# Rounding turns by an integer conversion, and a pair's whole chain in the step of its product

## The diff under test

Layer 1 only. ScalarE adds 0.25 turns and writes the sum to a 32-bit integer view of the tile, and the conversion rounds it; VectorE computes (integer - 0.25) - h, and one sine of -2 pi times that is the cosine, without Abs. The sine and the product of pair c+3 now stand in step c (before, those of pair c+2 did), and the two late steps of a tile, in which the order differed, are gone. All eight g_hi of a tile are made on ScalarE, in step c for pair c+2 (before, two on ScalarE for pair c+1 and six on VectorE for pair c+2). The mixes of the next tile but one are spread 2, 3, 2, 3, 2, 2 over steps 3 to 8, before 3, 3, 2, 2, 3, 1.

```diff
--- before.py
+++ after.py
@@ -22,6 +22,7 @@
 
 F32 = mybir.dt.float32
 F32R = mybir.dt.float32r
+I32 = mybir.dt.int32
 ALU = mybir.AluOpType
 ACT = mybir.ActivationFunctionType
 AX_X = mybir.AxisListType.X
@@ -29,7 +30,7 @@
 P = 128
 TOK = 512
 TWO_PI = 2.0 * math.pi
-ROUND = 1.5 * 2.0**23
+QUARTER = 0.25
 LEAD = 3
 G_BUFS = 4
 
@@ -62,7 +63,6 @@
         self.h_ready = sem(f"h_ready{n}")
         self.inner = sem(f"inner{n}")
         self.reduced = sem(f"reduced{n}")
-        self.folded = sem(f"folded{n}")
         self.func = sem(f"func{n}")
         self.g_ready = sem(f"g_ready{n}")
         self.g_hi_dve = sem(f"g_hi_dve{n}")
@@ -138,7 +138,7 @@
         acc_b = ps("acc_b", [P, TOK])
 
 
-        s1 = Signals(sem, 1, hi_on_act=(6, 7))
+        s1 = Signals(sem, 1, hi_on_act=tuple(range(PAIRS)))
         s2 = Signals(sem, 2, hi_on_act=(), earlier=s1)
         ident_zero, ident_ready = sem("ident_zero"), sem("ident_ready")
         taps_loaded, taps_step, taps_exp = sem("taps_loaded"), sem("taps_step"), sem("taps_exp")
@@ -188,7 +188,6 @@
 
         stages = [phase[:, 2, :], phase[:, 0, :], phase[:, 1, :], g[:, 0, :], g[:, 1, :], stage[:]]
         STAGE_ONLY = 5
-        G_PIECES = 5
         stage_of = [0, 1, 2, 3, 4] + [STAGE_ONLY] * (2 * PIECES - STAGE_ONLY)
 
         def stage_view(m):
@@ -433,14 +432,9 @@
         slot1, before1 = slot_plan(LEAD + 1)
         slot2, before2 = slot_plan(LEAD, 1)
         assert slot2[0] == (slot1[PAIRS - 1] + 1) % 3
-        mix_steps = {3: 3, 4: 3, 5: 2, 6: 2, 7: 3, 8: 1}
+        mix_steps = {3: 2, 4: 3, 5: 2, 6: 3, 7: 2, 8: 2}
         assert sum(mix_steps.values()) == MIX
         EARLY_MIX = -(-MIX // (LEAD + 1))
-
-        def is_late(c):
-
-
-            return c >= 1 and (c + LEAD) % PAIRS in (LEAD + 2, LEAD + 3)
 
         def turn_input(pe, i, t):
 
@@ -468,13 +462,11 @@
                     pe.wait_ge(x_taken, 2 * TAKES)
                 if c == 0:
                     pe.wait_ge(w_lo, EARLY_PIECES)
-                if is_late(c):
-                    second_product(pe, s1, layers[0], i, c)
                 if pair_exists(i, c + LEAD):
                     t = (c + LEAD) // PAIRS
                     first_product(pe, s1, layers[0], slot1, before1, i, c + LEAD, x_taken,
                                   tiles(i, t + 3, TAKES) if tile_exists(i, t + 2) else None)
-                if c >= 0 and pair_exists(i, c) and not is_late(c):
+                if c >= 0 and pair_exists(i, c):
                     second_product(pe, s1, layers[0], i, c)
                 t, k = body(c)
                 if c >= 1 and k == 1 and tile_exists(i, t + 2):
@@ -538,25 +530,16 @@
                     return
                 n = slot1[c % PAIRS]
                 act.wait_ge(s1.h_ready, pairs(i, c + 1))
-                act.activation(phase[:, n, :], slots[n][:],
-                               ACT.Identity, bias=ROUND).then_inc(s1.inner, 1)
-
-            def fold(i, c):
+                act.activation(phase[:, n, :].bitcast(I32), slots[n][:],
+                               ACT.Identity, bias=QUARTER).then_inc(s1.inner, 1)
+
+            def cosine(i, c):
 
                 if not pair_exists(i, c):
                     return
                 n = slot1[c % PAIRS]
                 act.wait_ge(s1.reduced, pairs(i, c + 1))
-                act.activation(phase[:, n, :], phase[:, n, :], ACT.Abs).then_inc(s1.folded, 1)
-
-            def cosine(i, c):
-
-                if not pair_exists(i, c):
-                    return
-                n = slot1[c % PAIRS]
-                act.wait_ge(s1.folded, pairs(i, c + 1))
-                act.activation(phase[:, n, :], phase[:, n, :], ACT.Sin,
-                               bias=math.pi / 2, scale=-TWO_PI).then_inc(s1.func, 1)
+                act.activation(phase[:, n, :], phase[:, n, :], ACT.Sin, scale=-TWO_PI).then_inc(s1.func, 1)
 
             def step(i, c):
                 t, k = body(c)
@@ -564,13 +547,9 @@
                     act.wait_ge(w_lo, EARLY_PIECES)
                 if c >= 1 and k == PAIRS:
                     take_output(act, i, t)
-                if not is_late(c):
-                    round_turns(i, c + LEAD)
-                fold(i, c + 2)
-                g_hi_on_act(act, s1, i, c + 1)
-                cosine(i, c + 2)
-                if is_late(c):
-                    round_turns(i, c + LEAD)
+                round_turns(i, c + LEAD)
+                g_hi_on_act(act, s1, i, c + 2)
+                cosine(i, c + LEAD)
                 if c < 0:
                     hi_of_weights(EARLY_PIECES + c + LEAD)
                 if c >= 1 and k == PAIRS - 1 and piece_at(i, t, 0) is not None:
@@ -648,7 +627,7 @@
                     return
                 dve.wait_ge(s1.inner, pairs(i, c + 1))
                 n = slot1[c % PAIRS]
-                dve.scalar_tensor_tensor(phase[:, n, :], phase[:, n, :], ROUND, slots[n][:],
+                dve.scalar_tensor_tensor(phase[:, n, :], phase[:, n, :].bitcast(I32), QUARTER, slots[n][:],
                                          ALU.subtract, ALU.subtract).then_inc(s1.reduced, 1)
 
             def activation(i, c):
@@ -663,23 +642,18 @@
 
             def step(i, c):
                 t, k = body(c)
-                if c == 1 - LEAD:
-                    dve.wait_ge(w_lo, G_PIECES)
+                if c < 2 - LEAD:
+                    dve.wait_ge(w_lo, EARLY_PIECES + c + LEAD)
                 mixes = []
                 if c >= 1 and tile_exists(i, t + 2):
                     first = sum(n for at, n in mix_steps.items() if at < k)
                     mixes = list(range(first, first + mix_steps.get(k, 0)))
-                if not is_late(c):
-                    reduce_turns(i, c + LEAD)
-                activation(i, c + 2)
+                reduce_turns(i, c + LEAD)
+                activation(i, c + LEAD)
                 if c >= 1 and k == 2 and tile_exists(i, t + 1):
                     lo_part_b1(dve, i, t + 1)
                 for m in mixes:
                     mix(dve, i, t + 2, m)
-                if pair_exists(i, c + 2):
-                    g_hi_on_dve(dve, s1, i, c + 2)
-                if is_late(c):
-                    reduce_turns(i, c + LEAD)
                 if c < 0:
                     lo_of_weights(EARLY_PIECES + c + LEAD)
                 if c < 1:
```

## What the kernel has to compute

```python
# mix: softmax-weighted sum over 7 taps per head, causal
h = x @ w_in                 # layer 1: 192 -> 2048
g = h * np.cos(h)
x = g @ w_out                # 2048 -> 192
h = x @ w_in2                # layer 2
g = np.where(h > 0.0, h, np.exp(np.minimum(h, 0.0)) - 1.0)
out = g @ w_out2
```

## The kernel as it stood

| | |
|---|---|
| median of three runs | 2455.43 us |
| profiled execution, its time / its span | 2455.93 us / 2454.1 us |
| busy: TensorE, VectorE, ScalarE, GpSimd | 98%, 65%, 66%, 55% of the span |
| granted TensorE clock over the span | 0.996 of full speed |
| 60 to 1320 us: VectorE's product (L662) waiting for the sine (L558) | 206.1 us, 160 times |
| same: Abs (L550) waiting for VectorE (L651) | 122.2 us |
| same: matmuls' weight loads for a slot (L254) waiting for the product (L662) | 24.6 us, 31 times |
| same: g_hi cast on VectorE (L376) | 201 of 711 ns |
| same: g_hi on ScalarE (L383) / Abs (L550) | 64 of 1051 ns / 251 of 1055 ns |
| same: low-part subtractions on VectorE (L317, L319) | 31 of 907 ns and 31 of 455 ns |
| GpSimd's g_lo (L388), whole span | 512 of 2441 ns |

### One profiled run, no edit

One profiled execution on the slowest core, in us unless ns is written; L12 is line 12 of the kernel. 1 busy time (PEld: TensorE's weight loads), 2 busy tenths in 40 slices (PEclk: granted clock), 3 DMA queues, 4 the chain that ended last, 5 costly groups with the idle time before them and its releaser, 6 DMA issues.

```text
span 2454.1 us, 31338 instructions
## 1 busy us (share of the span) xinstructions
PE 2400.2 (98%) x10624; PEld 1963.6 (80%) x10624; DVE 1588.9 (65%) x1872; ACT 1620.2 (66%) x1970; POOL 1347.9 (55%) x589
## 2 busy tenths in 40 slices
PE   5999999999999999999999999999999999999999
PEld 4887787877878778787778888888888888888887
DVE  7888788887888888878764444444444444444443
ACT  5777787777877877878765555555555555555554
POOL 2555555555555555565565555555555555555554
PEclk9999999999999999999999999999999999999999
DMA  3010000000000001011101100101101101101100
GB/s 86 16 31 29 16 30 15 30 30 15 30 15 30 30 15 38 24 47 33 52 31 33 39 26 32 38 26 32 38 26 32 38 26 32 38 26 32 39 14 13
DMA packets 84607, 75.07 MB, mean 31 GB/s; under 512 B 26193, under 2 KB 63057, under 8 KB 84561
## 3 DMA queue, kind: packets, MB, share of 16 engines
q1 hardware_dynamic: 84561, 74.48, 9.9%
HBM read 45.10 MB, written 29.36 MB: 30 GB/s over the span
## 4 chain that ended last, share of the span: by engine, by line
PE 62%; ACT 12%; issue 11%; POOL 8%; DVE 6%; DMA 0%; SPq 0%; DVEq 0%; POOLq 0%; ACTq 0%
PE acc_a L273 18%; PE acc_b L279 12%; POOL g_lo L388 7%; PE slot L254 6%; PE slot L257 6%; PE slot L258 6%; PE slot L256 6%; PE slot L255 6%; ACT phase L550 5%; DVE phase L651 2%; ACT phase L558 2%; ACT phase L541 2%; DVE g_hi L376 2%; ACT g_hi L383 1%; ACT xa_hi L308 1%
## 5 line engine op out<-in xcount | busy, mean ns | idle before, releaser
L388 POOL TENSOR_TENSOR g_lo<-g,g_hi 128x1024 fp32r<-128x1024 f32 x512 | 1249.7, 2441 | 1076.9 <-DVE g_hi L376 862.2
L902 DVE SCALAR_TENSOR_TENSOR g<-phase,slot 128x1024 f32<-128x1024 f32 x256 | 312.6, 1221 | 616.7 <-ACT phase L873 598.6
L871 ACT ACTIVATE phase<-slot 128x1024 f32<-128x1024 f32 x256 | 263.4, 1029 | 497.1 <-PE slot L258 497.1
L662 DVE TENSOR_TENSOR g<-phase,slot 128x1024 f32<-128x1024 f32 x256 | 312.3, 1220 | 208.1 <-ACT phase L558 207.2
L254 PE MATMUL slot<-xa_hi,in_a_hi 128*128 128x512 f32 x1024 | 407.6, 398 | 24.5 <-DVE g L662 16.5
L257 PE MATMUL slot<-xb,in_b_hi 128*128 128x512 f32 x1024 | 401.2, 392 | 0.0
L256 PE MATMUL slot<-xa_hi,in_a_lo 128*128 128x512 f32 x1024 | 401.0, 392 | 0.0
L255 PE MATMUL slot<-xa_lo,in_a_hi 128*128 128x512 f32 x1024 | 400.9, 392 | 0.0
L258 PE MATMUL slot<-xb,in_b_lo 128*128 128x512 f32 x1024 | 400.7, 391 | 0.0
L550 ACT ACTIVATE phase<-phase 128x1024 f32<-128x1024 f32 x256 | 270.1, 1055 | 123.0 <-DVE phase L651 122.2
L541 ACT ACTIVATE phase<-slot 128x1024 f32<-128x1024 f32 x256 | 259.4, 1026 | 132.5 <-PE slot L258 130.9
(11 more groups left out here) (81 smaller groups left out, 2442.0 us busy)
## 6 DMA issues: line engine op xcount, KB each, us to landing
x_raw<-mid SPq DMA_DIRECT2D x64, 256.0 KB, 2.8
out<-out_t SPq DMA_DIRECT2D x32, 384.0 KB, 2.6
x_raw<-in_x SPq DMA_DIRECT2D x32, 256.0 KB, 2.8
mid<-y_a SPq DMA_DIRECT2D x32, 256.0 KB, 2.1
mid<-y_b SPq DMA_DIRECT2D x32, 256.0 KB, 2.2
x_t<-mid SPq DMA_DIRECT2D x64, 128.0 KB, 3.2
x_raw<-in_x SPq DMA_DIRECT2D x64, 64.0 KB, 2.5
stage<-in_moe_w_out SPq DMA_DIRECT2D x4, 512.0 KB, 4.2
```

The source lines that it names most:

```text
L388: pool.tensor_tensor(g_lo[:, c % G_BUFS, :], g[:, c % 2, :], g_hi[:, c % G_BUFS, :].bitcast(F32), ALU.subtract).then_inc(s.g_lo_ready, 1)
```

## Expected

TensorE was nearly the bound, but VectorE's chain would set the tile: 37.2 us plus about 1.3 us waiting makes 38.5, taken as 38.6 against 38.1. At 0.5 us for 32 tiles, 16 us more: 2471 us, range 2438 to 2500.

## Timing with the edit

The edit cost 0.88% of the run time.

The changed kernel takes 2476.36 us (median of four runs, 2476.13 to 2477.92) against 2455.48 us: a ratio of 1.0088, 95% interval 1.0071 to 1.0106. It is slower by 21 us, inside the forecast range and 5 us from the forecast time.

A forecast was written before the change was run, and what follows sets the result against it.

The forecast's parts named there:

- the wait for the own pair's sine, as a serial chain: Layer 1, VectorE: reduction, wait for the same pair's sine, then product take about 3.5 us a pair, 27.9 us a tile.
- VectorE's wait at about 1.3 us: Layer 1, once a tile: ScalarE makes the next tile's high parts before rounding, so VectorE waits about 1.3 us beyond its product.
- the ordinary tile: A layer 1 tile of eight pairs was to take 38.6 us, 0.5 us more for each of 32 tiles.
- the 38.1 of before: Layer 1 tile before the change: about 38.1 us for eight pairs, about 37.4 us without TensorE's gaps.
- VectorE's other work: VectorE's mixes, about 8 us a tile by starts, and two low-part subtractions, 1.4 us, beside the pairs' 27.9 us.
- the mixes by their starts: VectorE's mixes in a layer 1 tile: about 9.0 us by durations, about 8 by starts since they overlap.
- the two low-part subtractions: Two VectorE subtractions in each layer 1 tile, taken to add 1.4 us to its chain.
- the way to a faster kernel: Shorter mixes and hidden high parts hold VectorE at 37.5 us a tile, about 2437 us; chance of over 0.2% faster 0.28.
- at most some 21 us can be won: Layer 1: TensorE works 1279.35 of 1300 us, so removing its idle time could win at most some 21 us.

## Afterwards

### Why the prediction was right, and where it was wrong

**The main cause.** I had forecast 2471 us, slower by 16 us; the changed kernel takes 2476.4 us. The change puts a pair's reduction (VectorE), sine (ScalarE) and product (VectorE) into one step. VectorE works in order, so it stands still for the sine of its own pair, 1.13 us for each of 252 pairs, 285 us in all. With its other work VectorE then has no slack against TensorE, and whatever delays it delays everything. Leaving out the sine alone brought the changed kernel from 2476.4 to 2410.2 us. Making the integer rounding alone, with the sine and product one pair behind as before, gave 2413.2 us: the arithmetic saves 42 us, the rest of the change costs 63 us. Little of that is the roundings and the mixes that moved: with the sine one pair behind, moving six of eight roundings to ScalarE as well gave 2428.8 us, and with the new spread of the mixes too 2437.8 us, and of these 25 us some 18 are long tiles, one in four, which the changed kernel does not have. Leaving out the sine also takes 1.06 us a pair off ScalarE; that this load is not the cause is argued from its waits (201.3 us for the reduction, 115.9 us for TensorE), not tested. Of the 63 us (tile marks of the two traces), 9 are lost before the second tile, 18 in the 22 after it (37.76 against 36.96 us each), 38 in the last eight; these sum to 65 us, the difference of the profiled spans (2476.1 and 2411.5). In these marks a tile ends where ScalarE begins to copy its accumulator (y_a).

**Right: the wait for the own pair's sine, as a serial chain.** I had put one pair at 3.5 us of VectorE's time with the sine in it; in the timeline a reduction starts at 834.95 us, its product at 837.29 and the operation after it at 838.43, 3.48 us in all. I had also put VectorE's wait at about 1.3 us in the step where ScalarE makes the next tile's high parts before it rounds the next pair; the timeline shows 1.28 us. A second wait of 0.30 to 0.39 us, in the step where ScalarE copies the next input, I had left out.

**Wrong in size, and in sign: the ordinary tile.** I forecast 38.5 to 38.6 us, slower than the 38.1 of before, and this was to be the whole loss; it takes 37.76 us and is faster, by 9 us over 22 tiles. The term at fault is VectorE's other work. I took about 8 us for the mixes by their starts; they take 7.1 us (0.72, 1.72, 1.06, 1.46, 1.06 and 1.05 us in their steps). I took 1.4 us for the two low-part subtractions; they take 0.86 us. Both had been longer before, where GpSimd's work ran into them: a subtraction at 826.07 us took 0.95 us and ended 0.29 us after GpSimd's operation. This shortening I had named only as the way to a faster kernel.

**Missed: the late tiles.** I costed one steady tile and multiplied by 32. Four late tiles of layer 1 (27 to 30) take 44.5 to 45.0 us, not 37.76. In them GpSimd also makes layer 2's low weight parts and works without a gap from one g_lo to the next. VectorE's operations are held for 4.2 to 4.3 us, TensorE then stops 5.27 us for the copy of y_a and restarts at half clock (0.50 granted), which costs 2.2 us more on ten matmuls. Putting GpSimd's weight work in step 3 or 4 instead of 2 moved the hold to other VectorE operations, 4.2 us each time, and gave 2477.0 and 2485.4 us. Moving ScalarE's weight rounding away from y_a gave 2471.9 us, so it is a small part. In the kernel with the integer rounding alone and in the one without the sine, the same GpSimd work costs no tile anything (36.96 us): the hold needs a chain without slack to become time. That the held operations are what lengthens these tiles is read from the chain of work that ended last, on which they stand; no run took GpSimd's weight work out of the changed kernel.

**Missed: the start.** The copy of the second tile's accumulator starts 4.6 us later than before (3.3 and 3.5 us in the two variants with the weight work in step 3). TensorE's wait for VectorE's low part of the output weights is 12.9 us there and was 4.2 us; VectorE now has the whole chain of a pair before each weight part. Without the sine the copy starts at 119.6 us, 5.0 us before that of the kernel before, so the sine's wait is in this loss too; the weight parts I did not test alone.

**Wrong: "at most some 21 us can be won".** I had read this bound from TensorE's idle time in the profile, 1300 - 1279.35 us. The integer rounding alone won 42 us: tiles of 38.17 us fell to 36.96 us, 1.2 us each, where the idle time showed about 0.6 us. The ends of matmuls are modelled in the profile, so short stops can hide in longer matmuls: from 50 to 1350 us one matmul counts for 227.6 ns of busy time before (1279.35 us, 5621 matmuls) and for 223.0 ns with the integer rounding alone (1296.11 us, 5812). The pace of layer 2 in the same trace, 36.9 us between two tiles' accumulator copies, with no idle TensorE, would have been the better floor.

That the time came out 5 us from the forecast is luck, and it did not become slower in the place I had named: the ordinary tiles, on which the forecast rested, are 0.8 us shorter than I said and quicker than before, the late ones are 6 us longer than I said, and the loss comes from these and from the start.

### What to carry to other kernels

An in-order engine that waits for another engine's answer to its own last operation pays that wait every time, even if its busy share falls; keep one independent item between the question and the answer, and change arithmetic and order in separate runs, since here a gain of 42 us was hidden behind a loss of 63. Before costing a steady tile, list the tiles that are not steady (first, last, those that prepare the next stage), and ask what slack they have. For a floor under TensorE, use the pace of a stretch in which it never waits, not the idle time shown.

### What the hardware showed that I had not expected

VectorE operations that read and write only SBUF do not run beside GpSimd's tensor_tensor: a 64x256 subtraction goes from 0.42 to 2.57 us, two tensor_scalar mixes from 0.74 to 4.96 us, three mixes from 1.80 to 6.00 us. Each held operation ends 0.1 to 0.6 us after a GpSimd operation does. The reduction and the product, whose second input is a PSUM slot, keep their 1.22 us beside a working GpSimd. In the Trainium skill, SBUF — State Buffer, section "SBUF: two separate sides", says that VectorE and GpSimd share a pair of ports as an exclusive lock held for the whole instruction, and counts VectorE operations with two SBUF inputs among those that need it; the traces agree, and also for the one-input tensor_scalar, which that section counts when it runs in a two-port mode.

Writing the sum as integers on ScalarE (1025 ns against 1026) and reading them on VectorE (1218 against 1212) cost nothing. The granted clock fell to 0.50 after a stop of 5.3 us and was at 1.00 again in the window from 1048 us on; after the 0.5 us stops of the middle tiles it stayed at 1.00. In the two kernels with six roundings on ScalarE, VectorE stops for up to 4.6 us with no named reason at the start of each new round of the loop over four tiles. The instruction queue q14 moved 45 packets in these two and 18 to 20 in the others, so a reload of instructions at the jump back is likely, but it stays untested.
